# Two routed expert layers: weights of short units staged earlier, compact ranking, and w2 of the second layer loaded later

**Profiler page.** The page is one execution under the profiler, slowest core; times in us unless marked ns, Lnnn a source line. Parts: engine busy times, 40 slices in busy tenths (PEclk is TensorE's granted clock), DMA queues, the critical chain, the costliest instruction groups (busy, mean ns, idle before and its releaser), DMA issues.

```text
span 2304.8 us, 39955 instructions
## 1 busy us (share of the span) xinstructions
PE 2135.5 (93%) x11440; PEld 1802.0 (78%) x11440; DVE 1697.3 (74%) x3720; ACT 1050.5 (46%) x1907; POOL 1331.4 (58%) x1572
## 2 busy tenths in 40 slices
PE   7999999999999892879999999997669999999986
PEld 5888888888888892868888888887658888888886
DVE  3888888888888577956777777766647777777775
ACT  2111111111111122866767677767546666666664
POOL 1999999999999214044666666645403333333332
PEclk8999999999999655989999999999979999999999
DMA  3111111111111125010111111111431111111110
GB/s 106 46 48 53 49 51 48 50 53 51 48 48 39 64 103 191 0 36 29 42 41 44 42 42 41 43 30 32 115 102 46 44 46 47 43 47 44 36 37 18
DMA packets 97842, 120.72 MB, mean 52 GB/s; under 512 B 15118, under 2 KB 83730, under 8 KB 97586
## 3 DMA queue, kind: packets, MB, share of 16 engines
q1 hardware_dynamic: 76914, 81.72, 12.2%
q0 software_dynamic: 18624, 36.41, 5.6%
q10 hardware_dynamic: 2176, 1.07, 0.2%
HBM read 82.41 MB, written 38.62 MB: 53 GB/s over the span
## 4 chain that ended last, share of the span: by engine, by line
PE 50%; issue 2%; DVE 1%; SPq 1%; ACT 1%; DMA 1%; POOL 0%; ACTq 0%; DVEq 0%; POOLq 0%
PE bank L1520 8%; PE bank L1522 8%; PE bank L1521 8%; PE bank L1190 8%; PE bank L1192 7%; PE bank L1191 7%; PE bank L1228 2%; PE bank L1185 1%; PE bank L1515 1%; PE bank L1557 1%; SPq L1142 1%; DVE w2s L1356 0%; DMA w_next<-w2b 0%; ACT ht L1280 0%; DVE ht L1350 0%
## 5 line engine op out<-in xcount | busy, mean ns | idle before, releaser
L1503 POOL DMA_INDIRECT out<-orow,xg_b x194 | 192.3, 991 | 430.2 <-DVE orow L1666 378.6
L1350 DVE SCALAR_TENSOR_TENSOR ht<-bank,ht 128x512 fp32r<-128x512 f32 x388 | 267.6, 691 | 193.8 <-ACT ht L1280 188.1
L1645 DVE SCALAR_TENSOR_TENSOR ht<-bank,ht 128x512 fp32r<-128x512 f32 x388 | 259.5, 687 | 160.0 <-ACT ht L1597 154.0
L1597 ACT ACTIVATE ht<-bank 128x512 fp32r<-128x512 f32 x388 | 229.3, 600 | 226.1 <-PE bank L1522 224.9
L1280 ACT ACTIVATE ht<-bank 128x512 fp32r<-128x512 f32 x388 | 232.8, 601 | 181.9 <-PE bank L1192 178.1
L1163 POOL DMA_INDIRECT regions<-srow,place_a x194 | 193.0, 995 | 211.4 <-DVE place_a L1431 157.2
L338 ACT ACTIVATE uparts<-us 128x540 fp32r<-128x540 f32 x64 | 41.9, 654 | 589.3 <-PE bank L367 463.8
L1153 POOL DMA_INDIRECT xg_a<-token_rows,pick x194 | 212.5, 1096 | 145.3 <-issue 145.3
L430 DVE TENSOR_TENSOR tmp<-bank,consts 90x512 f32<-90x512 f32 (+1 forms) x320 | 197.0, 616 | 51.8 <-POOL yb L514 38.5
L513 POOL TENSOR_TENSOR side<-tmp 90x256 f32<-90x256 f32 (+1 forms) x320 | 213.0, 666 | 17.2 <-DVE tmp L432 12.8
L514 POOL TENSOR_TENSOR side<-tmp 90x256 f32<-90x256 f32 (+1 forms) x320 | 213.1, 666 | 0.0
(11 more groups left out here) (217 smaller groups left out, 5771.3 us busy)
## 6 DMA issues: line engine op xcount, KB each, us to landing
us<-xc SPq DMA_DIRECT2D x64, 180.0 KB, 2.4
vs<-vc SPq DMA_DIRECT2D x64, 180.0 KB, 2.3
xe<-xc SPq DMA_DIRECT2D x64, 180.0 KB, 2.3
token_rows<-arow SPq DMA_DIRECT2D x18, 640.0 KB, 2.9
xg_b<-regions SPq DMA_DIRECT2D x41, 260.0 KB, 2.9
raw_a<-w1a SPq DMA_DIRECT2D x8, 512.0 KB, 6.4
w_whole<-w2a SPq DMA_DIRECT2D x8, 512.0 KB, 7.5
w_next<-w1b SPq DMA_DIRECT2D x8, 512.0 KB, 10.0
```

The source lines that it names most:

```text
L1350: V.scalar_tensor_tensor(ht[:, 1, cols], bank[:, g % 4, :], 0.0, ht[:, 0, cols].bitcast(F32), ALU.max, ALU.subtract).then_inc(hid_lo, 1)
L1597: nc.scalar.activation(ht[:, 0, 512 * g:512 * g + 512], bank[:, g % 4, :], ACT.Relu).then_inc(hid_hi, 1)
L1645: V.scalar_tensor_tensor(ht[:, 1, cols], bank[:, g % 4, :], 0.0, ht[:, 0, cols].bitcast(F32), ALU.max, ALU.subtract).then_inc(hid_lo, 1)
```

**Starting point.**

| what | value |
|---|---|
| time, median of 3 runs (lowest to highest) | 2308.98 us (2308.24 to 2312.4) |
| profiled execution, its span | 2306.57 us, 2304.8 us |
| busy over the span: PE, DVE, ACT, POOL | 93%, 74%, 46%, 58% |
| short units of the first layer, 1560 to 1640 us: PE, DVE, ACT busy of each 20 us | 15.5 to 16.8, 11.4 to 12.8, 12.7 to 14.8 us |
| between the layers, 1660 to 1680 us: PE busy, DMA | 0.21 us of 20, 312 GB/s |
| first matmul of the second layer in the chain | 1689.93 us |
| short units of the second layer, 2180 to 2280 us: PE busy of each 10 us | 8.2 to 9.1 us |
| staging a w1 part on ACT; splitting w2 on DVE; evicting a group on ACT, on DVE | 1.08; 1.23; 0.61, 0.69 us |

**Computes.**

```python
u = x * v                                   # (2, 11456, 128)
y = causal_long_convolution(u, filter)      # by FFT over 2 * 11456 points
x = (x * y).reshape(22912, 128)

def moe(x):                                 # 8 experts, D = 128, F = 1024
    e = argmax(x @ w_gate)                  # one expert for each token
    g = softmax(x @ w_gate)[e]              # second layer: also * sigmoid(x @ w_output_gate)[e]
    return g * (relu(x @ w1[e]) @ w2[e])

out = moe2(moe1(x))
```

**Change tried.** In short units, both layers stage w1 of the next unit before the first group of the current unit is evicted, and layer 2 of a unit runs one group behind each layer-1 group from group 0 on. The last ranking chains (of the sets from QUADS - 2 on) are laid into 6 slots in place of 14. The second layer's w2 is loaded by the queue of the second layer, behind the rows of units 0 and 1 and ahead of those of unit 2, and staged for unit 0 in its groups 6 and 7.

```diff
+def behind(i, g):
+    per = groups_of(i - 1) // groups_of(i)
+    if i < QUADS and g < 2:
+        return range(0, 2 * g)
+    return range(g * per, (g + 1) * per)
...
 # first layer
-    def sets_at(s, after):
-        return [m for m in range(SETS) if CLOSED[m] + after == s]
+    LONG = {k: k for k in range(1, 15)} | {"exps": 3, "gate_exp": 8, "rank": 9}
+    SHORT = {1: 1, 2: 1, 3: 2, 4: 2, 5: 3, 6: 3, 7: 3, 8: 4, 9: 4, 10: 5, 11: 5, 12: 6, 13: 6, 14: 6,
+             "exps": 2, "gate_exp": 4, "rank": 4}
+    def sets_at(s, part):
+        return [m for m in range(SETS) if CLOSED[m] + (LONG if m < QUADS - 2 else SHORT)[part] == s]
...
         sp.wait_ge(w2_staged, UNITS)
         for k in range(E):
-            sp.dma_start(w1_next[:, k * FF:(k + 1) * FF], w1b[k]).then_inc(next_in, 16)
-            sp.dma_start(w2_next[:, k * FF:(k + 1) * FF].rearrange("p (c d) -> p c d", d=D),
-                         w2b[k].rearrange("(c p) d -> p c d", p=P)).then_inc(next_in, 16)
+            sp.dma_start(next_weights[0][:, k * FF:(k + 1) * FF], w1b[k]).then_inc(next_in, 16)
...
 # TensorE, both layers
-            if 1 <= i <= UNITS and g:
-                per = groups_of(i - 1) // groups_of(i)
-                for k in range(g * per if g > 1 else 0, (g + 1) * per):
-                    layer2(i - 1, k)
             if g == 0 and i + 1 < UNITS:
                 turn(i + 1)
+            if 1 <= i <= UNITS:
+                for k in behind(i, g):
+                    layer2(i - 1, k)
...
-            for m in sets_at(s, 9):
+            for m in sets_at(s, "rank"):
                 rank(m, min(i + 2, UNITS))
...
 # ScalarE, first layer
+            if g == 0 and not quad and i + 1 < UNITS:
+                stage_w1(i + 1, 0)
+                stage_w1(i + 1, 1)
             if i < UNITS:
                 keep_hidden(i, g)
...
-            if g == (2 if quad else 1) and i + 1 < UNITS:
+            if g == 2 and quad and i + 1 < UNITS:
                 stage_w1(i + 1, 0)
-            if g == (3 if quad else 2) and i + 1 < UNITS:
+            if g == 3 and quad and i + 1 < UNITS:
                 stage_w1(i + 1, 1)
-            for m in sets_at(s, 3):
+            for m in sets_at(s, "exps"):
                 exps(m)
-            for m in sets_at(s, 8):
+            for m in sets_at(s, "gate_exp"):
                 gate_exp(m)
...
 # VectorE, first layer
-            for after in range(14, 0, -1):
-                for m in sets_at(s, after):
-                    choose(m, after)
+            for m in range(SETS):
+                for part in range(1, 15):
+                    if m in sets_at(s, part):
+                        choose(m, part)
...
 # SyncE, second layer
         for u in range(UNITS):
+            if u == 2:
+                for k in range(E):
+                    sp.dma_start(w2_whole[:, k * FF:(k + 1) * FF].rearrange("p (c d) -> p c d", d=D),
+                                 w2b[k].rearrange("(c p) d -> p c d", p=P)).then_inc(w2_in, 16)
...
 # ScalarE, second layer
+            if g == 0 and not quad and i + 1 < UNITS:
+                stage_w1(i + 1)
             if i < UNITS:
                 keep_hidden(i, g)
             if g == 0 and i + 1 < UNITS:
                 keep_x(i + 1)
-                stage_w1(i + 1)
-            if g == 1 and i < UNITS:
+                if quad:
+                    stage_w1(i + 1)
+            if g == (1 if i else 6) and i < UNITS:
                 stage_w2(i)
...
 # VectorE, second layer
+            if g == 0 and not quad and i + 1 < UNITS:
+                split_w1(i + 1)
             if i < UNITS:
                 keep_hidden(i, g)
...
-            if g == (2 if quad else 1) and i + 1 < UNITS:
+            if g == 2 and quad and i + 1 < UNITS:
                 split_w1(i + 1)
-            if g == (3 if quad else 2) and i < UNITS:
+            if g == ((3 if i else 7) if quad else 2) and i < UNITS:
                 split_w2(i)
```

More of the change, by code:

```diff
@@ L572, in build @@
                   sb("yt", [P, 2, 512], stack=layers))
-        a, over = first_layer(nc, sem, shared, sb, layers, bank, weights, next_weights, w1b, w2b, const, sconst, gate_s,
-                              pick, dest, skip, expert_at_a, run, token_rows, regions)
+        a, over = first_layer(nc, sem, shared, sb, layers, bank, weights, next_weights, w1b, const, sconst, gate_s, pick,
+                              dest, skip, expert_at_a, run, token_rows, regions)
         b = second_layer(nc, sem, shared, sb, Space(nc, low + 2 * weight_bytes), bank, next_weights, const, run,
-                         expert_at_b, row_at, tail_at, over, regions, out)
+                         expert_at_b, row_at, tail_at, over, regions, out, w2b)
         with nc.Block() as block:
@@ L1090, with first_layer @@
     w2_staged: object
-def first_layer(nc, sem, shared, sb, stack, bank, weights, next_weights, w1b, w2b, const, sconst, gate_s, pick, dest, skip,
+def first_layer(nc, sem, shared, sb, stack, bank, weights, next_weights, w1b, const, sconst, gate_s, pick, dest, skip,
               expert_at, run, source, regions):
@@ L1139, in sync @@
         sp.wait_ge(w2_staged, UNITS)
-        w1_next, w2_next = next_weights
         for k in range(E):
-            sp.dma_start(w1_next[:, k * FF:(k + 1) * FF], w1b[k]).then_inc(next_in, 16)
-            sp.dma_start(w2_next[:, k * FF:(k + 1) * FF].rearrange("p (c d) -> p c d", d=D),
-                         w2b[k].rearrange("(c p) d -> p c d", p=P)).then_inc(next_in, 16)
+            sp.dma_start(next_weights[0][:, k * FF:(k + 1) * FF], w1b[k]).then_inc(next_in, 16)
     def gpsimd(pool):
@@ L1449, in second_layer @@
 def second_layer(nc, sem, shared, sb, stack, bank, weights, const, run, expert_at, row_at, tail_at, over, regions,
-                 out):
+                 out, w2b):
     w1_whole, w2_whole = weights
     names = ("turned", "x_hi", "x_kept", "w1_hi", "w1_staged", "w2_hi", "w2_staged", "hid_done", "hid_hi", "hid_lo",
-             "hid_read", "y_kept", "rows_turned", "rows_kept", "chain", "issued", "listed", "tails_out")
+             "hid_read", "y_kept", "rows_turned", "rows_kept", "chain", "issued", "listed", "tails_out",
+             "w2_in")
     (turned, x_hi, x_kept, w1_hi, w1_staged, w2_hi, w2_staged, hid_done, hid_hi, hid_lo, hid_read, y_kept, rows_turned,
-     rows_kept, chain, issued, listed, tails_out) = (sem(f"m_{n}_b") for n in names)
+     rows_kept, chain, issued, listed, tails_out, w2_in) = (sem(f"m_{n}_b") for n in names)
     DEEP = 6
@@ L1584, in stage_w2 @@
             at = expert(act, u)
-            wait(act, hid_read, groups_before(u - 1) if u else 0)
+            if u:
+                wait(act, hid_read, groups_before(u - 1))
+            else:
+                act.wait_ge(w2_in, 16 * E)
             nc.scalar.activation(w2s[:, u % 2, 0, :], w2_whole[:, bass.ds(at, FF)], ACT.Copy).then_inc(w2_hi, 1)
@@ L1611, in scalar @@
         act.wait_ge(listed, 2)
-        act.wait_ge(over.next_in, 32 * E)
+        act.wait_ge(over.next_in, 16 * E)
         act.wait_ge(over.hid_read, groups_before(UNITS))
@@ L1618, in scalar @@
                 keep_y(i - 2)
+            quad = i < QUADS
+            if g == 0 and not quad and i + 1 < UNITS:
+                stage_w1(i + 1)
             if i < UNITS:
```

**Outcome.** About level: a run takes 0.37% more time than it did.

The change makes the kernel slower: 2317.94 us (median of 10 runs, 2315.82 to 2321.36) against 2309.2 us (10 runs, 2306.77 to 2312.4). The ratio is 1.0037, its 95% interval 1.0027 to 1.0047.

The account below looks back on a forecast made before the run. The long units, some nine tenths of the time with the convolution, were taken as unchanged. The change acts in three places: 2309 + 7 (first-layer short units) - 7 (between layers) - 7 (second-layer short units) = 2302 us, range 2284 to 2317.

Parts of the forecast that it names:

- the first layer's short units: First layer, short units: ranking matmul one group earlier makes two units about 18 us, from 17.0; some seven pairs, 7 us lost.
- the two early w1 copies: First layer, short units: two w1 copies fill the 2.03 us per unit in which ScalarE stood idle.
- ScalarE's wait for the hidden buffer: First layer, short units: ScalarE's 2.03 us idle per unit, until layer 2 of the unit before frees the buffer, goes.
- Between the layers: Layer change: unit 0's rows come some 11 us earlier, layer 2 and unit 2's rows wait for w2; 7 us gained.
- the term for w2: Between the layers: w2, 4 MB queued from about 1675 us, has its split some 7 us earlier than 1699.80 us.
- The second layer's short units: Second layer: of PE's 12.0 us in 13 waits for staged operands, 7 us gained; VectorE then nearly sets the pace.
- a way to the other side: First layer's ranking matmul stands 2 us longer per pair, w2 lands hardly earlier: 2318 us; chance of slower overall 0.25.

**Why the prediction was wrong.**

The main cause, outright: the compact ranking chain puts TensorE's ranking matmul ahead of the products of group 2, while that matmul has to wait until VectorE has split the next unit's x, because it writes into the bank that holds this x. With the matmul moved one slot later and nothing else changed, the kernel took 2295.99 us in place of 2317.94 us, and the first layer's short units took 132.3 us in place of 152.4 us (132.5 us before the change). The compact chains alone, put into the kernel before, made it 2323.94 us.

- **That the loss sits in the first layer's short units, at the ranking matmul, was right; its size was not.** The prediction followed the queues, got about 18 us for a pair of short units (one ranking chain) where it took 17.0 us, and charged 1 us for each of seven pairs, 7 us. The pair took 19.2 us, and the stage lost 19.9 us. By ScalarE's evictions of each unit's last group, five steady pairs lost 11 us, the first three short units 8 us (35.0 us where they took 26.9 us) and the last two 1 us. Why the first three lost so much was not broken down. This term is the step that failed, and it alone turns the sum: a loss of 7 us became one of 20 us.
- **Why it was larger.** The prediction followed the wait up to the ranking matmul and names no engine that waits behind it. The wait is a round trip: ScalarE evicts group 1, VectorE splits x, TensorE ranks and only then computes group 2, and ScalarE cannot evict group 2 sooner. After the change ScalarE stood idle 3.73 us and VectorE 3.12 us before that eviction, in a stretch in which TensorE had waited 2.59 us. With the matmul one slot later ScalarE went on from group 1 to group 2 in 0.69 us. TensorE's wait fell by 1.4 us (2.59 to 1.15) and the pair by 2.8 us (19.2 to 16.4). The Trainium skill, in "PSUM — Partial Sum Buffer", section "Engine vs sequencer instructions", says that the queues of ScalarE, VectorE and GpSimd are strictly first in, first out and that matmuls start in program order; the trace agrees, for the products of group 2 start 0.05 us behind the ranking matmul, although the last eviction that they need, of the unit before, had ended 7.8 us earlier.
- **Two other pieces of work cost time as well.** The prediction let the two early w1 copies fill idle time of ScalarE and put the ranking matmul behind the same work on ScalarE as before. But the copies, 2.01 us in one unit, now stand ahead of the evictions that the x split waits for: with them back behind the evictions the kernel took 2305.99 us. With the first exponential one slot later, so that ScalarE does not wait 1 us for VectorE, it took 2306.29 us, mostly because TensorE no longer waits for the eviction that stands behind that exponential (seven waits of 1.3 to 1.6 us in the kernel after). Each gives about 12 us against 2317.94 us. With the chains in 14 slots again, and the copies early, the kernel took 2290.37 us, 17 us less than the 2307.66 us measured beside it for the kernel before. Even there ScalarE's wait for the hidden buffer and the products, which the prediction let go altogether, did not go: it came to 3.9 us a pair where it had been 5.2 us (some 3 us in one unit and 2 us in the other, not 2.03 us in each).
- **The clock was missed, and matters little.** The granted clock fell below 1.00 in 10 of 14 stretches of 10 us in the short units (1530 to 1670 us; 0.72 in the lowest), matmuls taking 0.41 us for 0.28 us. With TensorE's waits filled by added matmuls the clock stayed at 1.00 from 1560 us on, and the kernel took 2315.45 us: at most 2.5 us gained.
- **Between the layers, 7 us were expected and 3.1 us came.** That the first product would come some 11 us earlier was right (10.2 us, counted from the end of the first layer). What failed is the term for w2: its split was to end 7 us earlier and ended 2.8 us earlier (40.5 us behind the last first-layer product, 43.3 us before). The prediction had w2 queued from about 1675 us, 18.5 us behind that product in the kernel before, which was near: its first transfer was issued 19.4 us behind it. But from there to the end of the split it took 21.1 us (17.4 us until the last transfer landed, 3.7 us for the two copies), where the forecast leaves 17.8 us. Until then TensorE could only run layer 1 of unit 0 and of the first two groups of unit 1, and within that it waited 4.5 us for the rows of unit 2, queued behind w2.
- **The second layer's short units were right:** 7 us expected, 6.3 us measured. As expected VectorE then comes close to setting the pace: of TensorE's waits that are left, 6.4 us are for its split of w2.

The sum as measured by parts, 2309 + 20 - 3 - 6, is about 2320 us, with 2317.94 us the median, just above the range given (2284 to 2317 us). The prediction named a way to the other side at 2318 us: a ranking matmul that waits 2 us longer per pair than counted, and a w2 that lands hardly earlier. In place and direction this is what happened, but that its figure was met is luck: by the prediction's own terms seven pairs at 2 us and a w2 that gains nothing give 2302 + 14 + 7 = 2323 us, while the pair came out 1.2 us above the count, the first three short units lost 8 us that the rival does not name, and the layer change still gained 3 us.

Left open: a ranking matmul with a place of its own would need no wait for x. The other seven banks hold other work at that time, and x of a short unit fills 256 of the 512 columns of the shared bank; neither another bank nor other columns of this one were tried.

**What to carry to other kernels.**

When a small matmul is moved earlier in an in-order queue, look at what it waits for and at what stands behind it: if the products behind it feed the engines that it waits for, its wait becomes a round trip through all of them. Here 1.4 us less idle time before it made the period 2.8 us shorter. Put such a step behind work that keeps the other engines fed, even if it could start no later. A change made of several parts should be timed by parts: here the other parts were worth 17 us together, and the compact chain took 26 to 28 us.

**What the runs showed of the hardware that was not expected.**

- A fallen clock costs little where TensorE has waits left: over 105 us of the short units (1545 to 1650 us) the granted clock of the kernel after was 0.93 in the mean, and holding it at 1.00 with added matmuls gave 1.5 to 2.5 us.
- More matmuls did not make the kernel slower: with 18 more in each wait it took these 1.5 to 2.5 us less.
- w1 and w2 are equally large, 4 MB. In the kernel after, w1 (pieces of 4 KB in memory) moved at 384 to 419 GB/s over seven slices of 1.25 us, small transfers included, and w2 (pieces of 512 B) at 287 to 296 GB/s over thirteen. Issuing the eight transfers took 3.81 us for w1 and 11.65 us for w2; whether the size of the pieces makes the rate was not tested. DMA's GB/s in the kernel after, 1675 to 1725 us, forty equal slices:

```profile
GB/s 0 0 52 301 419 410 416 413 400 394 384 316 183 111 129 147 144 8 0 41 186 241 337 291 296 291 291 290 289 292 290 288 291 287 294 290 49 13 0 0
```
